# Gated attention with two feed-forward layers: reordering the input split and the key ends, and identity products between the first pairs

**Trace summary.** The page is one execution under the profiler, slowest core; times in us unless marked ns, Lnnn a source line. Parts: engine busy times, 40 slices in busy tenths (PEclk is TensorE's granted clock), DMA queues, the critical chain, the costliest instruction groups (busy, mean ns, idle before and its releaser), DMA issues.

```text
span 1066.0 us, 24096 instructions
## 1 busy us (share of the span) xinstructions
PE 956.0 (90%) x9864; PEld 928.5 (87%) x9864; DVE 595.5 (56%) x1177; ACT 437.8 (41%) x849; POOL 254.3 (24%) x296
## 2 busy tenths in 40 slices
PE   0056697799999998999999999999999999999998
PEld 0055587798998998999999999999999999999998
DVE  6667587576775875767854467433333333333332
ACT  1012354344454454555554554333333333333333
POOL 5454242513513425124130133210101010100000
PEclk9999899899999999999999999999999999999999
DMA  9476464345245352453343224000000000000000
GB/s 229 114 158 150 93 129 103 72 107 132 58 90 127 80 123 66 87 123 76 60 114 65 58 67 126 1 1 24 23 1 23 1 23 1 23 1 23 1 23 23
DMA packets 164910, 74.62 MB, mean 70 GB/s; under 512 B 132864, under 2 KB 150976, under 8 KB 164800
## 3 DMA queue, kind: packets, MB, share of 16 engines
q1 hardware_dynamic: 161296, 69.54, 27.4%
q10 hardware_dynamic: 3504, 3.54, 1.6%
HBM read 51.12 MB, written 20.74 MB: 67 GB/s over the span
## 4 chain that ended last, share of the span: by engine, by line
PE 74%; issue 8%; POOL 7%; DVE 5%; SPq 2%; DMA 2%; ACT 1%; ACTq 0%; POOLq 0%; DVEq 0%
PE h_ps L591 12%; PE acc_ps L591 11%; PE acc_ps L592 11%; PE acc_ps L593 11%; PE h_ps L593 11%; PE h_ps L592 11%; PE at_ps L533 2%; POOL x_mid L1004 2%; POOL ba L1010 2%; PE at_ps L479 1%; DVE prod L813 1%; PE at_ps L498 1%; PE at_ps L512 1%; DMA d_e<-prod 1%; SPq L303 1%
## 5 line engine op out<-in xcount | busy, mean ns | idle before, releaser
L937 DVE SCALAR_TENSOR_TENSOR h_ps<-g,h_ps 128x384 f32<-128x384 f32 x256 | 143.6, 561 | 295.3 <-ACT g L734 178.1
L657 ACT ACTIVATE g_hi<-h_ps 128x384 fp32r<-128x384 f32 x256 | 125.5, 490 | 167.3 <-DVE h_ps L937 167.3
L591 PE MATMUL h_ps<-x_hi,wa_hi 128*128 128x384 f32 x384 | 134.6, 351 | 16.2 <-POOL x_lo L1072 16.1
L734 ACT ACTIVATE g<-h_ps,half_bias 128x384 f32<-128x384 f32 x128 | 74.5, 582 | 170.5 <-PE h_ps L593 170.4
L591 PE MATMUL acc_ps<-g_hi,wb_hi 128*128 128x384 f32 x384 | 137.7, 359 | 1.2 <-DVE wb_lo L894 1.2
L592 PE MATMUL acc_ps<-g_lo,wb_hi 128*128 128x384 f32 x384 | 131.3, 342 | 0.0
L593 PE MATMUL acc_ps<-g_hi,wb_lo 128*128 128x384 f32 x384 | 131.2, 342 | 0.0
L593 PE MATMUL h_ps<-x_hi,wa_lo 128*128 128x384 f32 x384 | 130.2, 339 | 0.0
L592 PE MATMUL h_ps<-x_lo,wa_hi 128*128 128x384 f32 x384 | 130.1, 339 | 0.0
L729 ACT ACTIVATE g<-h_ps,half_bias 128x384 f32<-128x384 f32 x128 | 74.4, 581 | 133.5 <-PE h_ps L593 133.0
L593 PE MATMUL acc_ps<-wa_hi,g_lo 128*128 128x384 f32 x384 | 128.3, 334 | 0.0
(11 more groups left out here) (129 smaller groups left out, 1733.6 us busy)
## 6 DMA issues: line engine op xcount, KB each, us to landing
pT<-d_p SPq DMA_DIRECT2D x32, 168.0 KB, 3.0
x_mid<-in_k SPq DMA_DIRECT2D x32, 144.0 KB, 3.5
d_k<-x_mid SPq DMA_DIRECT2D x16, 288.0 KB, 2.5
d_e<-prod SPq DMA_DIRECT2D x16, 288.0 KB, 2.8
kS<-d_e SPq DMA_DIRECT2D x64, 72.0 KB, 2.5
tm<-d_q SPq DMA_DIRECT2D x64, 72.0 KB, 2.5
tm<-d_k SPq DMA_DIRECT2D x64, 72.0 KB, 2.4
ba<-in_alpha SPq DMA_DIRECT2D x30, 144.0 KB, 3.6
```

The lines of the kernel that those rows point to most:

```text
L591: nc.tensor.matmul(out_ap, hi_l, hi_r, start=start, stop=False, skip_group_check=True)
L657: return nc.scalar.activation(dst, src, ACT.Copy, **kw)
L734: nc.scalar.activation(g[:, s % 2, :], h_ps[:, s % HBANKS, 0:U], ACT.Relu, bias=half_bias[:, 1:2], scale=1.0).then_inc(s_sq, 1)
L937: nc.vector.scalar_tensor_tensor(full, g[:, s % 2, :], ops[0], full, ops[1], ops[2]).then_inc(s_g, 1)
```

**Starting point.**

| | before |
|---|---|
| median of 3 runs | 1066.72 us (1065.86 to 1067.68) |
| profiled execution, its own time | 1067.82 us |
| its span in the trace | 1066.0 us |
| TensorE matmul busy | 956.0 us (90%) |
| VectorE / ScalarE / GpSimd busy | 595.5 / 437.8 / 254.3 us |
| mean granted clock of TensorE | 0.986 |

**Reference program.**

```python
# q, k, v, alpha: [4, 8, 768, 48]; w_in [384, 2048], w_out [2048, 384], twice; all float32
for t in range(S):
    state = alpha[:, :, t, :, None] * state + einsum('bhd,bhe->bhde', k[:, :, t], v[:, :, t])
    y[:, :, t] = einsum('bhd,bhde->bhe', q[:, :, t], state)
x = y.transpose(0, 2, 1, 3).reshape(3072, 384)
h = x @ w_in                                              # first layer
g = where(h >= 1, h, where(h <= -1, 0, (h + 1) ** 2 / 4))
x = g @ w_out
h = x @ w_in2                                             # second layer
out = (h * clip(h + 3, 0, 6) / 6) @ w_out2
```

**Change tried.** On GpSimd the three parts of the unit's input split stand in slots 8, 10 and 12 (before: 8, 11 and 12), and in each slot ahead of the rows' work instead of behind it. In SyncE's queue the key ends of units 0 and 1 go ahead of the next unit's alpha and of the sums. Weight group 3 is split twelve slots earlier, in the opening. TensorE multiplies the identity matrix by itself into the banks of `h_ps`, which nobody reads then: 34 times from the time that unit 0's key ends are worked out, and 16 times after the products of each of its first three pairs.

```diff
-        W_SPLIT = {(-2, 11): 0, (-2, 12): 1, (-2, 13): 2, (0, 1): 3, (0, 3): 4, (0, 5): 5, (0, 8): 6, (0, 11): 7}
+        W_SPLIT = {(-2, 11): 0, (-2, 12): 1, (-2, 13): 2, (-1, 5): 3, (0, 3): 4, (0, 5): 5, (0, 8): 6, (0, 11): 7}
...
                     write_k(b)
                     write_q(b)
-                    if unit_ok(b + 1):
-                        next_alpha(b + 1)
-                    if b:
+                    if b >= 2:
+                        if unit_ok(b + 1):
+                            next_alpha(b + 1)
                         write_S(b)
                     write_e(b)
+                    if b == 0:
+                        load_tm(n)
                     load_kS(n)
-                    load_tm(n)
+                    if b:
+                        load_tm(n)
                     if b + 1 == UNITS - 1:
                         next_k(b + 1)
-                    if b == 0:
+                    if b < 2:
+                        next_alpha(b + 1)
                         write_S(b)
                     load_S(n)
...
+            def busy(first, count):
+
+                for i in range(first, first + count):
+                    nc.tensor.matmul(h_ps[:, i % HBANKS, 0:P], ident[:, :], ident[:, :], start=True, stop=True,
+                                     skip_group_check=True)
+
             def opening(s):
 
                 k, part = place(s)
                 if s == 0:
+                    pe.wait_ge(s_kend, 1)
+                    busy(0, 34)
                     to_dims(0)
                     additions(0)
                 if part == 1:
                     products(k)
+                    busy(34 + 16 * k, 16 if k + 1 < PAIRS else 0)
...
+                if unit_ok(a) and s in (8, 10, 12):
+                    input_chunk(a, s // 2 - 4)
                 for b, i in rows_at(u, s):
...
-                if unit_ok(a) and s in (8, 11, 12):
-                    input_chunk(a, {8: 0, 11: 1, 12: 2}[s])
```

**Effect.** Change in run time: -2.3%.

The changed kernel takes 1043.24 us (median of 4 runs, 1040.70 to 1043.76) against 1067.20 us for the kernel before beside it: a ratio of 0.9772, 95% interval 0.9753 to 0.9792. The profiled execution took 1042.76 us, its span is 1040.9 us (before 1066.0), so the traces differ by 25.1 us.

A forecast was written before the change was run, and what follows sets the result against it. Until about 100 us a chain of transfers and short products was taken to bound the kernel, then TensorE's remaining waits. Terms 4 + 6.5 + 4 + 18, about 32 us, were cut to 29: 1038 us, between 1028 and 1050.

The forecast's parts named there:

- a next limit: Whole kernel: some of the about 32 us would be met by VectorE or the queue, so 29 us was taken.
- the opening: Before the block products: key ends and chunks sent sooner, first transposes 3 to 4 us sooner, shorter products; 4 us net.
- the wait for kS and the weight split: Unit 1's 5.7 us kS wait vanishes with its slow restart, 6.5 us; split leaving first block slots, 4 us.
- the input chunks with their restarts: Third input chunk no longer behind block products on GpSimd: 16.1 us of waits in four places; 18 us with restarts.
- The three shorter waits for x_lo, and the restarts: TensorE's waits for the third input chunk, other than the long one: 6 us, plus 5 for all restarts at full clock.
- The long wait for x_lo: The 9.0 us wait for the input chunk partly returns, VectorE standing at the next unit's first row; 7 us counted.
- a faster TensorE would save 1.5 us a pair: Opening: identity products keep the clock up, transposes' 1.53 us and products after shrink towards half, perhaps 1.5 us a pair.
- The way to slower: Identity products at slow clock overrun the opening's gaps by some 10 us, waits return on VectorE: 1077 us; slower 0.03.

**Why the prediction was right, and where its terms were off.**

**The main cause.** The kernel became 24 us faster (1067.20 to 1043.24 us), and the largest part of that, half or somewhat more, comes from one thing: GpSimd now splits the feed-forward input into its high and low part (`x_lo`) ahead of the rows' work. With that order alone the kernel before went from 1069.01 to 1053.73 us; with that order alone undone, the changed kernel took 1056.37 us, against 1043.37 us, in the same comparison, for the changed kernel without its identity products. TensorE had waited 16.1 us, in four places, for a chunk that stood in GpSimd's program behind two operations on a row, and at the end of unit 0 that row waited for a store. Two smaller parts add to it: storing unit 1's key ends first (undone: 1050.88 us) and splitting weight group 3 in the opening (undone: 1048.87 us). Against the same 1043.37 us the three parts are worth 13.0, 7.5 and 5.5 us, 26 us together. In that comparison the kernel before took 1071.80 us, 28.4 us more, so the parts hardly overlap.

**Forecast 1038 us, between 1028 and 1050, faster: it came to 1043.24 us.** The direction and the parts that carry it were right. The terms add up to 32.5 us, from which 3.5 were taken off for a next limit that was not named more closely than VectorE or the queue. By the lead of the changed kernel in the traces they measured 25.1 us: 1.1 for the opening (forecast 4), 11.6 for the wait for kS and the weight split (10.5) and 12.4 for the input chunks with their restarts (18). Two terms were too large.

**The wait for kS (the key ends loaded back for TensorE) and the weight split (forecast 6.5 and 4 us): right.** The lead grew from 1.1 to 12.7 us over the first slots of unit 0, 11.6 us against 10.5. One part of the reading was wrong without harm: the 1.2 us wait for wb_lo (the low part of a weight group), which was booked to this split, stood at 180 us, late in unit 0. It is 0.6 us with the split put back alone as well, and 1.2 us again only with the input split put back. With the key ends put back behind four loads of alpha and eight stores of sums, TensorE waited 7.1 us for kS again. The Trainium skill, "DMA: Bandwidth & Descriptors", section "Anatomy of one DMA — SWDGE (gpsimd) path", says that a semaphore's wait happens on the issuing sequencer before dispatch and that the DMA engines only consume their queues; that section describes GpSimd's path. The trace of SyncE agrees: in this stretch of the kernel before it waited 2.7 us for the stored key ends and only then issued the loads of kS and of the chunks of q and k, and the eight stores ahead had held it for 5.3 us.

**The three shorter waits for x_lo, and the restarts (forecast 6 us, and most of 5): right.** From slot 3 of unit 1 to the second layer the lead grew from 16.4 to 25.1 us, 8.7 us. Each wait of 2.35 us that went away gave about 4.1 us with its restart; nearly 1 us of that was lost again in each unit to a longer wait for pT, which VectorE makes (1.16 us instead of 0.20), which is short again with the input split put back (0.20 us). The prediction had no term for it.

**The long wait for x_lo (forecast 7 us and its restart): mis-sized.** The prediction said that it would partly return, since VectorE stands at the next unit's first row until the key ends are stored. That is what happens, but more returns than was counted: the lead rises by 11.7 us, to 24.4, and 8.0 are gone again by slot 3 of unit 1, so 3.7 stay. VectorE still sits 8.8 us idle for the store, and behind it TensorE waits 3.3 us for g_lo (the low part of the first layer's values) and later 2.3 us for a carried state. With unit 2's key ends stored ahead of alpha and the sums, VectorE's wait fell to 1.3 us, only 1.5 us of the lead was given back instead of 8.0, and the kernel took 1036.54 us, 6.4 us less by the spans. That is more than the 5.2 us by which the result missed the forecast; but the forecast had also taken off 3.5 us for such a limit and put the opening 2.9 us too high.

**The opening (forecast 4 us): mis-sized, near nothing.** The first pair was to start 3 to 4 us sooner since its loads go ahead of alpha. That reason was right: without the identity products it starts at 48.31 us instead of 53.16, and with them at 51.26. But the second pair's chunks are issued at 59.65 us against 59.93, since alpha and the eight stores still stand ahead of them, as the prediction had said, and the block products start 1.1 us earlier. Even that is inside the scatter: over the six kernels of this study that have the changed opening, whole or in part, they started between 99.19 and 101.57 us, and in the two with the old one at 100.72 and 101.09. That a faster TensorE would save 1.5 us a pair was the step that failed: the products got shorter (transposes 0.83 instead of 1.53 us), but each later pair still starts when its chunks land, and these landed only 1.3, 1.1 and 0 us sooner. The 34 products before the first pair run 10.39 us, to 2.95 us past the landing of its chunks. Without any of the identity products the kernel takes 1043.37 us, as with them within the scatter (1043.24 us, on another occasion; spans 1041.7 and 1040.9 us). The moved split cost the opening nothing that can be seen. The new place of unit 0's key ends in the queue was not undone by itself.

**The way to slower** (identity products at the slow clock overrun the gaps, and VectorE takes the rest back) did not come: the overrun ahead of the first pair, 2.95 us, fell into time in which the second pair had to wait anyway.

**What to carry to other kernels.**

In an engine that runs in program order, look at what an instruction stands behind, not only at what it waits for: here a 1 us operation with its input ready stood behind a row that waited for a store, and moving it up gave about half of the gain. After that, follow the same store to the next engine that waits for it: moving the chunk out of the way left VectorE waiting, and moving the store itself up in the queue gave a further 6.4 us. Keeping TensorE's clock up was worth nothing here, where each step begins with a transfer that lands hardly sooner when TensorE is done sooner.

**What the runs showed of the hardware that was not expected.**

The granted clock of a stretch does not always tell the pace of the products in it. In the kernel without identity products the trace says 1.00 from 100 to 113 us, while the first block products stand 0.32 us apart there and 0.17 to 0.18 us apart after 105 us; in the changed kernel, with the same spacing in its first products, it says 0.83 for the same stretch. Below stand, first for the kernel without them and then for the changed one, the row of the stretch (the granted clock is the third number from the end) and two of the first products (start us, us):

```profile
100.00:113.00 13.00, 12.72 (x83) 12.21 (x83) 4.88 (x11) 7.08 (x15) 2.31 (x7) 1.00 0.74 182
100.87 0.52 PE L602 MATMUL h_ps<-x_lo,wa_hi 128*128 128x384 f32 x1
101.19 0.52 PE L603 MATMUL h_ps<-x_hi,wa_lo 128*128 128x384 f32 x1
...
100.00:113.00 13.00, 12.60 (x83) 11.97 (x82) 5.32 (x13) 7.04 (x15) 2.31 (x7) 0.83 0.67 170
100.42 0.52 PE L605 MATMUL h_ps<-x_lo,wa_hi 128*128 128x384 f32 x1
100.74 0.52 PE L606 MATMUL h_ps<-x_hi,wa_lo 128*128 128x384 f32 x1
```

The spacing of equal products was the safer reading: 0.32 us is nearly twice 0.17 us, as the two levels, 1.2 and 2.4 GHz, are apart.
